# A Fourier stage with six feature tiles a batch, four of 128 tokens and two of packed rests, in place of eight of 72

## The chip, the cores and the metric

One core of a Trainium2 chip. The metric is the device time of one execution in microseconds, median of three.

## The reference

Three blocks in a row on 8 batches of 576 tokens with 512 features. The change touches the Fourier part of the third.

```python
x = linear_attention(q, k, v)          # softmax over features of q, over tokens of k
x = channel_mix(x, mu_k, mu_r, w_k, w_v, w_r)
X = np.fft.fft(x, axis=1)              # along 576 tokens
X = np.fft.fft(X, axis=2)              # along 512 features
u = x + np.real(X).astype(np.float32)
un = (u - mean(u)) / np.sqrt(var(u) + 1e-06)
out = u + np.maximum(un @ w_ch1, 0.0) @ w_ch2
```

## The kernel before

Stage one computes attention and channel mix batch by batch; stage two, the Fourier stage, runs from about 664 to 813 us; stage three is the MLP on blocks of 512 tokens. Every product in float32 precision is three float32r matmuls of hi and lo parts (`split3`). In the Fourier stage symmetries fold the 576 tokens of a batch into four classes of 144 or 145 token positions (`fold`, split into `g_hi` and `g_lo`). `features` multiplies a tile of positions by the feature tables and leaves `y`, which ScalarE and VectorE split into `y_hi` and `y_lo`; `tokens` multiplies `y` by the token tables, six blocks of 96 tokens a batch, and `turn_x2` transposes x2, loaded into the single buffer `x2T`, to be added. Each class is two feature tiles of 72 or 73 positions. The load of the next `x2T` follows the last transpose of a batch, and the first two transposes of the next batch come after its last two feature tiles.

Of the kernel before, what the change touches and what calls it, by code (L numbers as in the profile page):

```python
# [18 lines left out]
F32 = mybir.dt.float32  # L19
# [5 lines left out]
P = 128  # L25
TOK = 96
# [6 lines left out]
def build(nc, q, k, v, mu_k, mu_r, w_k, w_v, w_r, w_ch1, w_ch2, ident_in, dft_feat, dft_seq, x2_dram, x2f_dram, u_dram, out):  # L33
# [16 lines left out]
    YN = D // 2 + 4  # L50
    MN = D // 2 + 2
    CLS = 4
    TILES = 2 * CLS
    tile_at = [0] + [QT * i + 1 for i in range(1, TILES)]
    tile_len = [QT + 1] + [QT] * (TILES - 1)
    class_at = [0, 2 * QT + 1, HALF + 1, HALF + 1 + 2 * QT, S + 1]
    ORDER = [0, 2, 1, 3]
    NU = 4
    RING = 4
# [62 lines left out]
    two = ExitStack()  # L122
    ND = 8
    feat_hi, feat_lo = (sb(two, f"feat_{x}", [P, 2, 2, YN], F32R) for x in ("hi", "lo"))
    seq_hi, seq_lo = (sb(two, f"seq_{x}", [QT + 1, CLS, 2, HALF], F32R) for x in ("hi", "lo"))
    seq_pad = sb(two, "seq_pad", [P, 480])
    x2fT = sb(two, "x2fT", [P, NC, S])
    tables_at = ExitStack()
    stage_dft = sb(tables_at, "stage_dft", [P, ND, HALF])
    tables_at.close()  # L130
    fold = sb(two, "fold", [P, NC, S + 1])
    ed = sb(two, "ed", [P, 2, NC, HALF + 1])
    kmix_end = sb(two, "kmix_end", [P, 1068])
    x2T = sb(two, "x2T", [P, NC, S])
    ub = sb(two, "ub", [TOK, NU, D])
    x2f_end = sb(two, "x2f_end", [P, 348])
    g_hi, g_lo = (sb(two, f"g_{x}", [P, NC, S + 1], F32R) for x in ("hi", "lo"))
    y_hi, y_lo = (sb(two, f"y_{x}", [QT + 1, TILES, YN], F32R) for x in ("hi", "lo"))
    qs = sb(two, "qs", [TOK, 2, MN])
    ds = sb(two, "ds", [TOK, 2, 2, MN])  # L140
    two.close()
# [30 lines left out]
    for a in range(2):  # L172
        for c in range(2):
            chunks.append((dft_feat[a, c * P:(c + 1) * P, :], feat_hi[:, a, c], feat_lo[:, a, c]))
    for i in range(TILES):
        rows = tile_len[i]
        chunks.append((dft_seq[i, 0:rows, :], seq_hi[0:rows, i // 2, i % 2], seq_lo[0:rows, i // 2, i % 2]))
    DFT_READY = len(chunks)
    def w2(f):
        hi, lo, at = (w2a_hi, w2a_lo, 0) if f < NA else (w2b_hi, w2b_lo, NA) if f < NA + NM else (w2c_hi, w2c_lo, NA + NM)  # L180
# [212 lines left out]
    def fold_class(e, b, c):  # L393
        e.wait_ge(diff_done2 if c > 1 else sum_done, b + 1)
        after(e, g_hi_done, CLS * b)
        after(e, g_lo_done, CLS * b - (CLS - 1 - c))
        x = ed[:, c // 2]
        first = 1 if c == 3 else 0
        count = class_at[c + 1] - class_at[c]
        far = x[:, :, HALF - first:HALF - first - count:-1]  # L400
        e.tensor_tensor(fold[:, :, class_at[c]:class_at[c + 1]], x[:, :, first:first + count], far,
                        ALU.subtract if c in (1, 2) else ALU.add).then_inc(odd_ready if c > 1 else even_ready, 1)

    def x_bank(q):
# [229 lines left out]
    def _(pe):  # L634
# [199 lines left out]
        def fourier(b, last):  # L834
            def turn_x2(q):
                after(pe, u_added, NT * b + (q - 3 if q > 3 else q - 5 if q < 2 else q - 5))
                if q == 0:
                    pe.wait_ge(x2T_in, DMA * (b + 1))
                g, j = q // JT, q % JT
                for c in range(NC):  # L840
                    mm = pe.transpose(x_bank(q)[0:TOK, c * P:(c + 1) * P],  # L841
                                      x2T[:, c, 2 * TOK * j + g:2 * TOK * (j + 1):2], ident[:])
                mm.then_inc(x_full, 1)

            def features(i):
                c, a = i // 2, i // 2 % 2
                if i % 2 == 0:
                    pe.wait_ge(g_hi_done, CLS * b + (c + 1))
                    pe.wait_ge(g_lo_done, CLS * b + (c + 1))
                if i == 2 and b == 0:  # L850
                    pe.wait_ge(x2_made, 8 * B)
                if i in (2, 3):
                    after(pe, ds_ready, NT * b)
                elif i >= 4:
                    pe.wait_ge(y_lo_done, TILES * b + (i - 3))
                else:
                    after(pe, u_added, NT * b - (2 - i))
                rows, tok = tile_len[i], slice(tile_at[i], tile_at[i] + tile_len[i])
                for odd in range(2):
                    of = slice(odd * YN // 2, (odd + 1) * YN // 2)  # L860
                    for k in range(2):
                        mm = split3(y_bank(i)[0:rows, of], g_hi[:, 2 * odd + k, tok], g_lo[:, 2 * odd + k, tok],
                                    feat_hi[:, a, k, of], feat_lo[:, a, k, of], k == 0, k == 1)
                mm.then_inc(y_full, 1)

            def tokens(q):
                g, at = q // JT, slice(q % JT * TOK, (q % JT + 1) * TOK)
                pe.wait_ge(y_lo_done, TILES * b + (4 if q == 0 else TILES))
                if q == 0:
                    after(pe, ds_ready, NT * b - 1)  # L870
                if q >= 2:
                    pe.wait_ge(ds_ready, NT * b + (q - 1))
                for a in range(2):
                    for t in range(2):
                        i = 4 * g + 2 * a + t
                        k = tile_len[i]
                        mm = split3(bank[pq_bank(q) + a][0:TOK, 0:MN], seq_hi[0:k, 2 * g + a, t, at], seq_lo[0:k, 2 * g + a, t, at],
                                    y_hi[0:k, i, 0:MN], y_lo[0:k, i, 0:MN], t == 0, t == 1)
                mm.then_inc(pq_full, 1)

            for i in range(TILES):
                features(i)
                if i >= TILES - 2 and b > 0:
                    turn_x2(i - (TILES - 2))
            for q in range(NT):
                if last and q == NT - 1:
                    turn(0, range(1))
                tokens(q)
                if q == 0 and b == 0:
                    turn_x2(0)  # L890
                    turn_x2(1)
                if 1 <= q < NT - 1:
                    turn_x2(q + 1)
            if last:
                turn(0, range(1, NJ))
# [53 lines left out]
    def _(act):  # L949
# [102 lines left out]

        def split_fold(b, c):
            after(act, y_full, TILES * b)
            of = slice(class_at[c], class_at[c + 1])
            act.wait_ge(odd_ready if c > 1 else even_ready, 2 * b + (c % 2 + 1))
            act.copy(g_hi[:, :, of], fold[:, :, of]).then_inc(g_hi_done, 1)

# [70 lines left out]
        def fourier(b, last):  # L1129
            def q_copy(q):  # L1130
                act.wait_ge(pq_full, NT * b + (q + 1))
                after(act, ds_ready, NT * b + (q - 1))
                act.copy(qs[:, q % 2], bank[pq_bank(q) + 1][0:TOK, 0:MN]).then_inc(q_copied, 1)

            for i in range(TILES):
                act.wait_ge(y_full, TILES * b + (i + 1))
                k = tile_len[i]
                act.copy(in_order(y_hi[0:k, i]), by_columns(y_bank(i)[0:k])).then_inc(y_hi_done, 1)
                if i == 6 and 1 <= b <= IN_FOURIER - DFT_READY:
                    chunk_hi(DFT_READY + b - 1)  # L1140
                if last and i == 3:
                    roots(0)
            for q in range(NT):
                if last and q == NT - 1:
                    act.wait_ge(g_lo_done, CLS * B)
                    turn_hi(0, range(1))
                q_copy(q)
                if not last and q < CLS:
                    split_fold(b + 1, q)
            if last:  # L1150
                turn_hi(0, range(1, NJ))
# [25 lines left out]
    def _(dve):  # L1177
# [333 lines left out]
        def fourier(b, last):  # L1511
            for i in range(TILES):
# [9 lines left out]
                    norm(0, i)  # L1522
                if last and i in (4, 5):
                    norm(0, i - 1)
                if i == 7 and 1 <= b <= IN_FOURIER - DFT_READY and b % 2 == 1:
                    chunk_lo(DFT_READY + b - 1)
            for q in range(NT):
                if last and q == NT - 1:
# [52 lines left out]
    def _(pool):  # L1581
# [90 lines left out]


        def fold_lo(b, c):
            of = slice(class_at[c], class_at[c + 1])
            pool.wait_ge(g_hi_done, CLS * b + (c + 1))
            pool.tensor_tensor(g_lo[:, :, of], fold[:, :, of], g_hi[:, :, of].bitcast(F32),
                               ALU.subtract).then_inc(g_lo_done, 1)
# [10 lines left out]
                    fold_lo(b + 1, c)  # L1689

        wait_full(pool, last_use("gate1", 3))
        for c in range(CLS):
            fold_lo(0, c)
        fold_features(2 * B - 1)
# [13 lines left out]
def tables(seq, feat):  # L1708
# [13 lines left out]
    cols = 2 * np.arange(feat // 4 + 2)[None, :]  # L1722
    feat_t = np.stack([np.concatenate([wave(fn, n * cols, feat), wave(fn, n * (cols + 1), feat)], 1) for fn in (np.cos, np.sin)])
    q = seq // 8
    seq_t = np.zeros((8, q + 1, seq // 2))
    for i in range(8):
        start, rows = [0, q + 1, 0, q, 0, q, 1, q + 1][i], q + 1 if i == 0 else q
        t = np.arange(start, start + rows)[:, None]
        m = wave((np.cos, np.sin)[i // 2 % 2], t * (2 * np.arange(seq // 2)[None, :] + i // 4), seq)
        seq_t[i, 0:rows] = np.where((t == 2 * q) & (i // 2 in (0, 3)), m / 2, m)  # L1730
    return {"identity": np.eye(128, dtype=np.float32), "dft_feat": feat_t.astype(np.float32),
            "dft_seq": seq_t.astype(np.float32)}

# [17 lines left out]
```

## Time and profile before

| | |
|---|---|
| median of 3 | 1619.42 us (1619.39 to 1628.5) |
| profiled execution | 1621.44 us, span 1619.6 us |
| granted TensorE clock, mean | 0.998 |
| TensorE busy | 1569.1 us (97%), 9744 matmuls |
| VectorE / ScalarE / GpSimd busy | 701.9 / 522.1 / 361.6 us |
| TensorE idle from 655 to 812 us, waiting for the load of x2T | 3.5 us, in 5 waits |

Matmuls are pipelined: one is shown as 0.23 us long when the next starts 0.065 us later, so a rate is read from starts, not from durations. The chain of waits follows the work that ended last back from instruction to releaser.

### The profile page before, as it was taken

How to read it: one execution, taken by the hardware profiler on the slowest of the kernel's cores; microseconds unless marked ns; L12 is line 12 of the kernel's file. 1: busy time of each engine (PE TensorE's matmuls, PEld its weight loads, DVE VectorE, ACT ScalarE, POOL GpSimd, SP SyncE). 2: the span in 40 equal slices, each digit the busy share in tenths (PEclk: the TensorE clock that was granted, in tenths of full speed). 3: DMA queues.
4: the chain of work that ended last, by engine and by line, in shares of the span. 5: the costliest groups of instructions: out<-in, count | busy, mean ns of one | idle time of the engine just before them, and what ended most of it. 6: DMA issues, size and time to landing. Idle time of an engine off the chain costs nothing.

```text
span 1619.6 us, 25854 instructions
## 1 busy us (share of the span) xinstructions
PE 1569.1 (97%) x9744; PEld 1412.3 (87%) x9744; DVE 701.9 (43%) x1345; ACT 522.1 (32%) x984; POOL 361.6 (22%) x221
## 2 busy tenths in 40 slices
PE   4799999999999999999999999999999999999998
PEld 4799999999999999999988888888888888888887
DVE  6656464646464644688843223131212222221311
ACT  4555455554545454344432111111111111111110
POOL 3435151524252425666422000000000000000000
PEclk9999999999999999999999999999999999999999
DMA  9550414142323123466550202010010202020100
GB/s 190 118 118 30 118 38 108 51 95 62 89 69 78 51 56 101 150 217 192 185 182 27 78 1 78 0 63 15 13 65 0 78 0 78 0 78 0 52 1 26
DMA packets 163901, 119.48 MB, mean 74 GB/s; under 512 B 119109, under 2 KB 136710, under 8 KB 161798
## 3 DMA queue, kind: packets, MB, share of 16 engines
q1 hardware_dynamic: 162790, 118.73, 25.5%
q8 instruction: 36, 0.59, 0.1%
q10 hardware_dynamic: 1056, 0.00, 0.0%
q14 instruction: 19, 0.16, 0.0%
HBM read 80.96 MB, written 37.75 MB: 73 GB/s over the span
## 4 chain that ended last, share of the span: by engine, by line
PE 84%; DVE 5%; DMA 3%; POOL 2%; issue 2%; ACT 2%; SPq 1%; DVEq 0%; ACTq 0%; POOLq 0%
PE bank L339 26%; PE bank L341 26%; PE bank L340 26%; DMA x2T<-x_scratch 3%; PE bank L688 2%; PE bank L715 1%; POOL xk_lo L1607 1%; POOL xr_lo L1602 1%; PE bank L841 1%; PE bank L831 1%; PE bank L701 1%; DVE kmix L1184 1%; DVE qmax L1236 1%; DVE kmix L1182 1%; ACT xr_hi L981 0%
## 5 line engine op out<-in xcount | busy, mean ns | idle before, releaser
L1558 DVE SCALAR_TENSOR_TENSOR h_lo<-bank,h_hi 128x512 fp32r<-128x512 f32 x144 | 99.6, 691 | 565.4 <-ACT h_hi L1161 565.4
L1161 ACT ACTIVATE h_hi<-bank 128x512 fp32r<-128x512 f32 x144 | 86.2, 598 | 657.9 <-PE bank L341 657.9
L339 PE MATMUL bank<-unT_hi,w_hi 128*128 128x512 f32 x576 | 224.2, 389 | 1.7 <-DVE unT_lo L1508 1.7
L341 PE MATMUL bank<-unT_hi,w_lo 128*128 128x512 f32 x576 | 224.1, 389 | 0.0
L340 PE MATMUL bank<-unT_lo,w_hi 128*128 128x512 f32 x576 | 224.1, 389 | 0.0
L339 PE MATMUL bank<-sq_hi,wv_hi 128*128 128x288 f32 x512 | 161.5, 316 | 6.0 <-DVE sq_lo L1362 5.8
L339 PE MATMUL bank<-xk_hi,wk_hi 128*128 128x288 f32 x512 | 158.6, 310 | 8.2 <-DVE sq_lo L1362 6.5
L341 PE MATMUL bank<-xk_hi,wk_lo 128*128 128x288 f32 x512 | 152.0, 297 | 0.0
L340 PE MATMUL bank<-xk_lo,wk_hi 128*128 128x288 f32 x512 | 151.9, 297 | 0.0
L341 PE MATMUL bank<-sq_hi,wv_lo 128*128 128x288 f32 x512 | 151.5, 296 | 0.0
L340 PE MATMUL bank<-sq_lo,wv_hi 128*128 128x288 f32 x512 | 151.4, 296 | 0.0
L1367 DVE SCALAR_TENSOR_TENSOR bank<-bank,relu 128x288 f32<-128x288 f32 x128 | 59.1, 462 | 168.9 <-ACT relu L1014 168.6
L339 PEld LDWEIGHTS bank<-unT_hi,w_hi 128*128 128x128 f32 x576 | 108.1, 188 | 24.3 <-DVE unT_lo L1508 2.0
L341 PEld LDWEIGHTS bank<-unT_hi,w_lo 128*128 128x128 f32 x576 | 108.1, 188 | 22.5
L340 PEld LDWEIGHTS bank<-unT_lo,w_hi 128*128 128x128 f32 x576 | 108.1, 188 | 22.4
L339 PEld LDWEIGHTS bank<-xk_hi,wk_hi 128*128 128x128 f32 x512 | 96.5, 189 | 13.3 <-DVE sq_lo L1362 10.5
L339 PEld LDWEIGHTS bank<-sq_hi,wv_hi 128*128 128x128 f32 x512 | 96.6, 189 | 11.6 <-DVE sq_lo L1362 9.5
L1602 POOL TENSOR_TENSOR xr_lo<-rmix,xr_hi 128x1152 fp32r<-128x1152 f32 x15 | 39.9, 2659 | 269.6 <-ACT xr_hi L981 269.6
L340 PEld LDWEIGHTS bank<-sq_lo,wv_hi 128*128 128x128 f32 x512 | 96.7, 189 | 1.7
L340 PEld LDWEIGHTS bank<-xk_lo,wk_hi 128*128 128x128 f32 x512 | 96.8, 189 | 0.8
L341 PEld LDWEIGHTS bank<-xk_hi,wk_lo 128*128 128x128 f32 x512 | 96.5, 188 | 0.0
L341 PEld LDWEIGHTS bank<-sq_hi,wv_lo 128*128 128x128 f32 x512 | 96.3, 188 | 0.0
(191 smaller groups left out, 3560.9 us busy)
## 6 DMA issues: line engine op xcount, KB each, us to landing
kn<-in_k SPq DMA_DIRECT2D x64, 144.0 KB, 3.3
vn<-in_v SPq DMA_DIRECT2D x64, 144.0 KB, 3.7
x_scratch<-x2o SPq DMA_DIRECT2D x64, 144.0 KB, 2.0
x2f_scratch<-x2f SPq DMA_DIRECT2D x32, 288.0 KB, 2.6
x2fT<-x2f_scratch SPq DMA_DIRECT2D x8, 1152.0 KB, 7.3
x2T<-x_scratch SPq DMA_DIRECT2D x8, 1152.0 KB, 7.2
u_scratch<-ub SPq DMA_DIRECT2D x48, 192.0 KB, 2.6
un<-u_scratch SPq DMA_DIRECT2D x9, 1024.0 KB, 7.6
```

The costliest lines, as they stand in the source:

```text
L339: nc.tensor.matmul(out_, l_hi, r_hi, start=first, stop=False)
L340: nc.tensor.matmul(out_, l_hi, r_lo, start=False, stop=False)
L341: return nc.tensor.matmul(out_, l_lo, r_hi, start=False, stop=last)
L688: mm = pe.matmul(misc(u)[:, c * KV:(c + 1) * KV], kn[:, t, 4 * g + 2 * c:4 * g + 2 * c + 2, :].rearrange("p h d -> p (h d)"), vn[:, t, 2 * ...
L701: mm = pe.transpose(misc(u)[:, c * TOK:(c + 1) * TOK], qn[:, t, 2 * c:2 * c + 2, :].rearrange("p h d -> p (h d)"), ident[0:TOK, 0:TOK])
L715: pe.matmul(misc(u)[:, 0:HALF + 1], kvn[:, c], qT[:, c, h * HALF:(h + 1) * HALF + 1], start=True, stop=True).then_inc(misc_full[u[0]], 1)
L831: mm = pe.transpose(turn_bank(n, j)[:, c * P:(c + 1) * P], un[:, j, c * P:(c + 1) * P], ident[:])
L841: mm = pe.transpose(x_bank(q)[0:TOK, c * P:(c + 1) * P], x2T[:, c, 2 * TOK * j + g:2 * TOK * (j + 1):2], ident[:])
L1161: act.activation(h_hi[:, f % RING], bank[4 + f % 2][:], ACT.Relu).then_inc(h_hi_done, 1)
L1367: dve.scalar_tensor_tensor(out=bank[4 + f % 2][:, 0:HALF], in0=bank[4 + f % 2][:, 0:HALF], scalar=0.0, in1=relu1[:], op0=ALU.max, op1=ALU. ...
L1558: dve.scalar_tensor_tensor(out=h_lo[:, f % RING], in0=bank[4 + f % 2][:], scalar=0.0, in1=h_hi[:, f % RING].bitcast(F32), op0=ALU.max, op1 ...
L1602: pool.tensor_tensor(xr_lo[:, h], rmix[:, h], xr_hi[:, h].bitcast(F32), ALU.subtract).then_inc(xr_lo_done, 1)
```

## The change

A class of 144 or 145 positions becomes one tile of 128 and a rest of 16 or 17. The rests of classes 0 and 2 share one tile, those of 1 and 3 another, at columns 0 and 32 with zeros between, so a batch has six feature tiles of 12 matmuls. A token block still has 12 matmuls: for each of two classes three over 128 rows and three over the 16 or 17 rows of its rest. The two packed tiles need two classes each, so feature tiles 1 to 3 wait for more classes than before. GpSimd fills the gaps with zeros once.

```diff
-    TILES = 2 * CLS
-    tile_at = [0] + [QT * i + 1 for i in range(1, TILES)]
-    tile_len = [QT + 1] + [QT] * (TILES - 1)
-    class_at = [0, 2 * QT + 1, HALF + 1, HALF + 1 + 2 * QT, S + 1]
+    MAIN, LEFT = P, 32
+    TILES = CLS + 2
+    class_len = [2 * QT + 1] + [2 * QT] * (CLS - 1)
+    rest = [n - MAIN for n in class_len]
+    PAIR = 2 * MAIN + LEFT + rest[2]
+    class_at = [a * PAIR + g * (MAIN + LEFT) for g in range(2) for a in range(2)]
+    GW = 2 * PAIR
+    MAINS, LEFTS = [0, 1, 4, 5], [2, 3]
+    tile_at = [0, PAIR, MAIN, PAIR + MAIN, MAIN + LEFT + rest[2], PAIR + MAIN + LEFT + rest[3]]
+    tile_len = [MAIN, MAIN, LEFT + rest[2], LEFT + rest[3], MAIN, MAIN]
...
             def features(i):
-                c, a = i // 2, i // 2 % 2
-                if i % 2 == 0:
-                    pe.wait_ge(g_hi_done, CLS * b + (c + 1))
-                    pe.wait_ge(g_lo_done, CLS * b + (c + 1))
+                a = i % 2
+                if i < CLS:
+                    pe.wait_ge(g_hi_done, CLS * b + (i + 1))
+                    pe.wait_ge(g_lo_done, CLS * b + (i + 1))
+                if i == 2:
+                    pe.wait_ge(g_lo_done, CLS * b + CLS - 1)
...
                 for a in range(2):
-                    for t in range(2):
-                        i = 4 * g + 2 * a + t
-                        k = tile_len[i]
-                        mm = split3(bank[pq_bank(q) + a][0:TOK, 0:MN], seq_hi[0:k, 2 * g + a, t, at], seq_lo[0:k, 2 * g + a, t, at],
-                                    y_hi[0:k, i, 0:MN], y_lo[0:k, i, 0:MN], t == 0, t == 1)
+                    c = 2 * g + a
+                    i, part = MAINS[c], slice(0, MAIN)
+                    split3(bank[pq_bank(q) + a][0:TOK, 0:MN], seq_hi[part, c, at], seq_lo[part, c, at],
+                           y_hi[part, i, 0:MN], y_lo[part, i, 0:MN], True, False)
+                    i, part = LEFTS[a], slice(LEFT * g, LEFT * g + rest[c])
+                    mm = split3(bank[pq_bank(q) + a][0:TOK, 0:MN], seq_hi[part, CLS + a, at], seq_lo[part, CLS + a, at],
+                                y_hi[part, i, 0:MN], y_lo[part, i, 0:MN], False, True)
...
         wait_full(pool, last_use("gate1", 3))
+        for a in range(2):
+            pad = slice(a * PAIR + MAIN + rest[a], a * PAIR + MAIN + LEFT)
+            pool.memset(g_hi[:, :, pad].bitcast(F32), 0.0)
+            pool.memset(g_lo[:, :, pad].bitcast(F32), 0.0)
```

## Rows read from the trace of the kernel before

**Rows 1.** Chain of waits, 655 to 812 us: start, length, what.
```profile
736.61 7.15 DMA x2T<-x_scratch
743.89 0.66 PE bank L841 x4
...
754.94 7.88 DMA x2T<-x_scratch
```

**Rows 2.** Timeline, 735 to 762 us: start, length, engine, line, operation, idle before.
```profile
736.19 0.36 PE L339 MATMUL bank<-y_hi,seq_hi 72*96 72x258 f32 x1
...
736.39 0.28 PE L340 MATMUL bank<-y_lo,seq_hi 72*96 72x258 f32 x1
...
739.47 0.40 ACT L1138 CAST y_hi<-bank 72x260 fp32r<-72x260 f32 x1 [0.38 <-PE bank L341]
...
740.25 0.40 ACT L1138 CAST y_hi<-bank 72x260 fp32r<-72x260 f32 x1 [0.38 <-PE bank L341]
```

**Rows 3.** Timeline of TensorE in stage one, 100 to 170 us.
```profile
105.33 0.82 PE L701 MATMUL bank<-ident,qn 96*128 96x96 f32 x8
```

More of the change, by code:

```diff
@@ L124, in build @@
     feat_hi, feat_lo = (sb(two, f"feat_{x}", [P, 2, 2, YN], F32R) for x in ("hi", "lo"))
-    seq_hi, seq_lo = (sb(two, f"seq_{x}", [QT + 1, CLS, 2, HALF], F32R) for x in ("hi", "lo"))
-    seq_pad = sb(two, "seq_pad", [P, 480])
+    seq_hi, seq_lo = (sb(two, f"seq_{x}", [P, CLS + 2, HALF], F32R) for x in ("hi", "lo"))
+    seq_pad = sb(two, "seq_pad", [P, 1632])
     x2fT = sb(two, "x2fT", [P, NC, S])
@@ L130, in build @@
     tables_at.close()
-    fold = sb(two, "fold", [P, NC, S + 1])
+    fold = sb(two, "fold", [P, NC, GW])
     ed = sb(two, "ed", [P, 2, NC, HALF + 1])
-    kmix_end = sb(two, "kmix_end", [P, 1068])
+    kmix_end = sb(two, "kmix_end", [P, 944])
     x2T = sb(two, "x2T", [P, NC, S])
@@ L136, in build @@
     x2f_end = sb(two, "x2f_end", [P, 348])
-    g_hi, g_lo = (sb(two, f"g_{x}", [P, NC, S + 1], F32R) for x in ("hi", "lo"))
-    y_hi, y_lo = (sb(two, f"y_{x}", [QT + 1, TILES, YN], F32R) for x in ("hi", "lo"))
+    g_hi, g_lo = (sb(two, f"g_{x}", [P, NC, GW], F32R) for x in ("hi", "lo"))
+    y_hi, y_lo = (sb(two, f"y_{x}", [P, TILES, YN], F32R) for x in ("hi", "lo"))
     qs = sb(two, "qs", [TOK, 2, MN])
@@ L174, in build @@
             chunks.append((dft_feat[a, c * P:(c + 1) * P, :], feat_hi[:, a, c], feat_lo[:, a, c]))
-    for i in range(TILES):
-        rows = tile_len[i]
-        chunks.append((dft_seq[i, 0:rows, :], seq_hi[0:rows, i // 2, i % 2], seq_lo[0:rows, i // 2, i % 2]))
+    for i in range(CLS + 2):
+        rows = MAIN if i < CLS else 2 * LEFT
+        chunks.append((dft_seq[i, 0:rows, :], seq_hi[0:rows, i], seq_lo[0:rows, i]))
     DFT_READY = len(chunks)
@@ L398, in fold_class @@
         first = 1 if c == 3 else 0
-        count = class_at[c + 1] - class_at[c]
+        count = class_len[c]
         far = x[:, :, HALF - first:HALF - first - count:-1]
-        e.tensor_tensor(fold[:, :, class_at[c]:class_at[c + 1]], x[:, :, first:first + count], far,
+        e.tensor_tensor(fold[:, :, class_at[c]:class_at[c] + count], x[:, :, first:first + count], far,
                         ALU.subtract if c in (1, 2) else ALU.add).then_inc(odd_ready if c > 1 else even_ready, 1)
@@ L867, in tokens @@
                 g, at = q // JT, slice(q % JT * TOK, (q % JT + 1) * TOK)
-                pe.wait_ge(y_lo_done, TILES * b + (4 if q == 0 else TILES))
+                if q < 2:
+                    pe.wait_ge(y_lo_done, TILES * b + (4 if q == 0 else TILES))
                 if q == 0:
@@ L1054, in split_fold @@
             after(act, y_full, TILES * b)
-            of = slice(class_at[c], class_at[c + 1])
+            of = slice(class_at[c], class_at[c] + class_len[c])
             act.wait_ge(odd_ready if c > 1 else even_ready, 2 * b + (c % 2 + 1))
@@ L1138, in fourier @@
                 act.copy(in_order(y_hi[0:k, i]), by_columns(y_bank(i)[0:k])).then_inc(y_hi_done, 1)
-                if i == 6 and 1 <= b <= IN_FOURIER - DFT_READY:
+                if i == TILES - 1 and 1 <= b <= IN_FOURIER - DFT_READY:
                     chunk_hi(DFT_READY + b - 1)
@@ L1524, in fourier @@
                     norm(0, i - 1)
-                if i == 7 and 1 <= b <= IN_FOURIER - DFT_READY and b % 2 == 1:
+                if i == TILES - 1 and 1 <= b <= IN_FOURIER - DFT_READY and b % 2 == 1:
                     chunk_lo(DFT_READY + b - 1)
@@ L1674, in fold_lo @@
         def fold_lo(b, c):
-            of = slice(class_at[c], class_at[c + 1])
+            of = slice(class_at[c], class_at[c] + class_len[c])
             pool.wait_ge(g_hi_done, CLS * b + (c + 1))
@@ L1724, in tables @@
     q = seq // 8
[L1725 to L1730, printed above, removed]
+    seq_t = np.zeros((6, 128, seq // 2))
+    for c in range(4):
+        t = np.arange(c == 3, 2 * q + (c in (0, 3)))[:, None]
+        m = wave((np.cos, np.sin)[c % 2], t * (2 * np.arange(seq // 2)[None, :] + c // 2), seq)
+        m = np.where((t == 2 * q) & (c in (0, 3)), m / 2, m)
+        main, left = (m[:128], m[128:]) if c < 2 else (m[-128:], m[:-128])
+        seq_t[c] = main
+        seq_t[4 + c % 2, c // 2 * 32:c // 2 * 32 + len(left)] = left
     return {"identity": np.eye(128, dtype=np.float32), "dft_feat": feat_t.astype(np.float32),
```

## The prediction

> Where the change acts, TensorE looks like the bound, with little idle time, but a loop through a transfer sets the period. x2T has one buffer. After the last transpose of a batch the load of the next x2T is issued, lands about 7.2 us later, and only then can the next batch's first transpose run; the issues at 736.61 and 754.94 us are 18.3 us apart and the chain of waits runs through the load and the transposes at 743.89 us [rows 1]. The feature matmuls fill the time of the load.
>
> A feature tile of twelve matmuls takes 0.78 us, from 739.47 to 740.25 us [rows 2]. Two tiles fewer free 1.56 us of TensorE a batch, 12.5 us over eight batches. But six of the eight tiles, and then four of the six, plus the last token block, run inside the load. The rest of the loop stays: one feature tile, the second transpose, five token blocks of twelve matmuls and their transposes. So from the second batch on I expect the saved time to come back as a longer wait for x2T. Real gains: the first batch, where fewer tiles pass through the copies, at most 1.56 us, and about 1 us in batches that now wait little.
>
> A weight load of 128 columns instead of 72 may pace the short matmuls: eight transposes with 128-column loads take 0.82 us, about 0.08 us each [rows 3], against 0.065 us. That would lengthen the one tile on the loop by 0.2 us, 1.4 us over seven batches, and is otherwise hidden. The sum is about 2 us less.
>
> The strongest way to end slower: token blocks now alternate between matmuls of 128 rows and of 16 or 17, and if each switch costs what the first matmul after transposes loses, 0.20 us to the next instead of 0.12 [rows 2], four switches in some 42 token blocks on the path cost 13 us, and the time is 1631 us.
>
> Predicted: 1617.5 us, range 1613 to 1624; faster by over 1% 0.03, within 1% 0.91, slower by over 1% 0.06.

## The result, and the profile after

The changed kernel is slower.

| | before | after |
|---|---|---|
| median of 6 | 1621.03 us (1619.39 to 1628.5) | 1688.4 us (1664.58 to 1720.26) |
| ratio | | 1.0342, interval 1.0295 to 1.0389 |
| profiled execution | 1621.44 us, span 1619.6 us | 1720.26 us, span 1718.2 us |
| granted TensorE clock, mean | 0.998 | 0.948 in the profiled execution |
| TensorE busy | 1569.1 us, 9744 matmuls | 1675.3 us, 9552 matmuls |

There are 192 matmuls fewer, as the change says, and 106 us more of TensorE busy time. The six times go with the mean granted clock: 1664.58 us at 0.986, 1672.48 at 0.979, 1688.05 at 0.970, 1688.75 at 0.968, 1704.09 at 0.960, 1720.26 us at 0.948. The ratio leaves out the two longest of these runs, so it is not the quotient of the two medians, which is 1.0416.

The table by stretch of the changed kernel: stretch in us, then length, busy time and number of instructions of TensorE, its weight loads, VectorE, ScalarE and GpSimd, the granted clock, the DMA share and GB/s.

```profile
690.00:710.00 20.00, 20.00 (x100) 17.99 (x99) 7.09 (x16) 2.71 (x7) 5.84 (x4) 0.50 0.45 148
710.00:730.00 20.00, 20.00 (x76) 14.85 (x75) 7.73 (x19) 4.68 (x10) 6.23 (x5) 0.50 0.15 46
...
750.00:770.00 20.00, 20.00 (x158) 16.76 (x157) 13.11 (x33) 6.76 (x16) 10.86 (x7) 1.00 0.54 171
770.00:790.00 20.00, 20.00 (x154) 16.27 (x152) 13.66 (x33) 6.51 (x15) 10.87 (x7) 1.00 0.49 161
```

The same table of the kernel before:

```profile
690.00:710.00 20.00, 19.85 (x216) 19.74 (x215) 16.33 (x39) 8.64 (x20) 13.87 (x8) 1.00 0.64 213
...
750.00:770.00 20.00, 18.72 (x202) 18.61 (x201) 16.15 (x38) 8.56 (x21) 13.02 (x8) 1.00 0.65 202
```

TensorE is shown as busy throughout in either kernel, so the busy share tells nothing here. The counts do: 202 to 216 matmuls in 20 us before, 154 to 158 after at the full clock of 2.4 GHz, and 76 to 100 in the stretches where the clock is 0.50, which is 1.2 GHz. Two things have gone wrong: the stage is slower at the full clock, and it loses the full clock in long stretches.

A token block of the changed kernel at full clock, from the timeline of TensorE (start, length, operation):

```profile
754.31 0.36 PE L345 MATMUL bank<-y_hi,seq_hi 128*96 128x258 f32 x1
754.51 0.28 PE L346 MATMUL bank<-y_lo,seq_hi 128*96 128x258 f32 x1
754.62 0.28 PE L347 MATMUL bank<-y_hi,seq_lo 128*96 128x258 f32 x1
754.83 0.37 PE L345 MATMUL bank<-y_hi,seq_hi 16*96 16x258 f32 x1
755.04 0.28 PE L346 MATMUL bank<-y_lo,seq_hi 16*96 16x258 f32 x1
755.16 0.28 PE L347 MATMUL bank<-y_hi,seq_lo 16*96 16x258 f32 x1
755.37 0.36 PE L345 MATMUL bank<-y_hi,seq_hi 128*96 128x258 f32 x1
```

Read the starts. Within a group of three they are 0.12 us apart, as before. From the last of a group to the first of the next it is 0.21 us, and from that one to the second again 0.20 us [rows 2 show 0.20 us only behind transposes]. Each change between 128 rows and 16 thus costs about 0.17 us: a group of three takes 0.53 us instead of 0.36. The transposes of successive blocks start 2.54 us apart, at 753.87 and 756.41 us, instead of 1.88. In the kernel before, the timeline of TensorE has:

```profile
733.95 0.60 PE L841 MATMUL bank<-ident,x2T 128*96 128x128 f32 x4
...
735.83 0.60 PE L841 MATMUL bank<-ident,x2T 128*96 128x128 f32 x4
...
737.59 0.28 PE L341 MATMUL bank<-y_hi,seq_lo 72*96 72x258 f32 x1
737.71 0.23 PE L339 MATMUL bank<-feat_hi,g_hi 128*73 128x130 f32 x1
737.77 0.23 PE L340 MATMUL bank<-feat_lo,g_hi 128*73 128x130 f32 x1
```

There a matmul over 72 rows passes to one over 128 after 0.12 us, and the next follows 0.06 us later: from 72 to 128 rows nothing is lost. The clock of the changed kernel falls for the first time here, in the first token block of the first batch, and a block then takes 4.34 us from transposes to transposes:

```profile
671.29 0.36 PE L345 MATMUL bank<-y_hi,seq_hi 128*96 128x258 f32 x1 [0.60 <-DVE y_lo L1459]
...
672.14 0.34 PE L347 MATMUL bank<-y_hi,seq_lo 17*96 17x258 f32 x1
672.41 0.53 PE L345 MATMUL bank<-y_hi,seq_hi 128*96 128x258 f32 x1
...
679.38 1.10 PE L847 MATMUL bank<-ident,x2T 128*96 128x128 f32 x4
...
683.72 1.10 PE L847 MATMUL bank<-ident,x2T 128*96 128x128 f32 x4
```

The feature tiles of the changed kernel, at full clock again:

```profile
763.54 0.28 PE L345 MATMUL bank<-feat_hi,g_hi 128*128 128x130 f32 x1
763.65 0.27 PE L346 MATMUL bank<-feat_lo,g_hi 128*128 128x130 f32 x1
...
764.58 0.22 PE L345 MATMUL bank<-feat_hi,g_hi 128*48 128x130 f32 x1
764.64 0.22 PE L346 MATMUL bank<-feat_lo,g_hi 128*48 128x130 f32 x1
```

A feature matmul on a tile of 128 starts 0.111 us after the last, one on a packed tile 0.062 us, against 0.065 us before. A batch's features take 48 x 0.111 + 24 x 0.062 = 6.8 us; before, 96 x 0.065 = 6.2 us. The load of x2T, which was in the chain of waits [rows 1], is out of the chain of the changed kernel; the shares of that chain by engine, from the page of the profile:

```profile
PE 90%; DVE 4%; POOL 2%; issue 2%; ACT 1%; SPq 1%; DMA 0%; DVEq 0%; ACTq 0%; POOLq 0%
```

The Trainium skill, "TensorEngine Tiling (Array Packing)", Key Properties, says that changing the tiling mode of the array, not only the tile, drains TensorE.

The Trainium skill, "TensorE: Matmul & The Clock Gate", section on LDWEIGHTS, gives a weight load as its columns divided by 1.2, in ns; by that, 128 columns are an estimated 107 ns, and the 0.111 us from start to start agree. The transposes with 128 weight columns that start about 0.08 us apart [rows 3] do not.

### The profile page after: what moved, and what is told of

Read it like the earlier page. It is cut to its first block, busy times and chain, and to the rows that moved or that the text cites. A ratio compares the mean times of both kernels' runs of the same rounds, so it can differ in the third digit from the quotient of the medians.

```text
span 1718.2 us, 25409 instructions
## 1 busy us (share of the span) xinstructions
PE 1675.3 (98%) x9552; PEld 1475.7 (86%) x9552; DVE 696.4 (41%) x1328; ACT 515.5 (30%) x966; POOL 353.0 (21%) x224
## 4 chain that ended last, share of the span: by engine, by line
PE 90%; DVE 4%; POOL 2%; issue 2%; ACT 1%; SPq 1%; DMA 0%; DVEq 0%; ACTq 0%; POOLq 0%
PE bank L345 29%; PE bank L347 27%; PE bank L346 27%; PE bank L847 2%; PE bank L694 2%; PE bank L721 1%; POOL xk_lo L1618 1%; POOL xr_lo L1613 1%; PE bank L837 1%; PE bank L707 1%; DVE qmax L1247 1%; DVE kmix L1193 1%; DVE kmix L1195 1%; ACT xr_hi L992 0%; SPq L478 0%
```

## Experiments

Between them the runs take the change apart: wide feature tiles without narrow rests, narrow rests without wide tiles, the same matmuls with half the changes of row count, and rests of another row count. All medians are set against 1621.84 us (18 runs) or, for the last, 1621.7 us (7 runs) of the kernel before.

### Rests over 80 rows

```diff
-    tile_len = [MAIN, MAIN, LEFT + rest[2], LEFT + rest[3], MAIN, MAIN]
+    WIDE = 80
+    tile_len = [MAIN, MAIN, WIDE, WIDE, MAIN, MAIN]
...
-                    i, part = LEFTS[a], slice(LEFT * g, LEFT * g + rest[c])
+                    i, part = LEFTS[a], slice(0, WIDE)
...
-        seq_t[4 + c % 2, c // 2 * 32:c // 2 * 32 + len(left)] = left
+        seq_t[4 + c, c // 2 * 32:c // 2 * 32 + len(left)] = left
```

> The changed kernel, but the rest matmuls of the token blocks run over 80 rows, the rows of the other classes met by zeros in the token table, so that no matmul of a token block has fewer than 80 rows; the two packed feature tiles are 80 positions wide. Theory (each change between 128 rows and 16 or 17 rows delays the next matmul by about 0.08 us at either end of a group of three, and the clock falls because of it): matmuls of a block start 0.12 us apart again, a block with its transposes takes 1.88 us as before, the granted clock stays near 1.00, and the time is about 1623 us; the 128-column feature tiles, 0.111 us a matmul, stay and cost at most one tile's 0.56 us a batch on the path. Rival (the wide feature tiles, or having six of them, slow the stage and bring the clock down): 1645 us or more with a clock under 0.99.

Measured: 1626.43 us (1623.2 to 1628.35), ratio 1.0017 (0.9999 to 1.0036), clock 0.998. The timeline of TensorE and, in the second fence, the chain of waits:

```profile
733.93 0.60 PE L848 MATMUL bank<-ident,x2T 128*96 128x128 f32 x4
...
734.61 0.28 PE L348 MATMUL bank<-y_hi,seq_lo 128*96 128x258 f32 x1
734.73 0.28 PE L346 MATMUL bank<-y_hi,seq_hi 80*96 80x258 f32 x1
734.85 0.28 PE L347 MATMUL bank<-y_lo,seq_hi 80*96 80x258 f32 x1
...
735.81 0.60 PE L848 MATMUL bank<-ident,x2T 128*96 128x128 f32 x4
```

```profile
719.73 7.03 DMA x2T<-x_scratch
...
738.48 7.30 DMA x2T<-x_scratch
757.49 7.46 DMA x2T<-x_scratch
```

From 128 to 80 rows nothing is lost: starts are 0.12 us apart and the block with its transposes takes 1.88 us. With that the load of x2T is back in the chain, 18.75 to 19.0 us from issue to issue in these rows against 18.3 us [rows 1]; the one wide feature tile on the loop, 1.34 us instead of 0.78, is an estimated 0.56 us of that. Six tiles, wide ones among them, cost some 5 us, which is at the edge of the noise, and no clock. The rival falls.

### The kernel before, its second tiles cut to 17 rows

```diff
-                        k = tile_len[i]
+                        k = tile_len[i] if t == 0 else 17
```

> The kernel before with its eight feature tiles, but in each class the second tile's three token matmuls take only its first 17 rows; the other 55 rows' contribution is left out. Theory (row changes): a block with its transposes grows from 1.88 to about 2.5 us, the batch period from 18.3 to about 21.6 us at full clock, the time to about 1644 us at full clock and more where the clock falls. Rival (wide feature tiles): within 3 us of the kernel before, clock near 1.00.

This kernel leaves out what the other rows of the second tiles contribute. Measured: 1715.46 us (1712.86 to 1718.23), ratio 1.0566 (1.0516 to 1.0615), clock 0.949. The timeline of TensorE where the clock falls:

```profile
731.52 0.68 PE L841 MATMUL bank<-ident,x2T 128*96 128x128 f32 x4
731.96 0.36 PE L339 MATMUL bank<-y_hi,seq_hi 73*96 73x258 f32 x1
...
732.50 0.35 PE L339 MATMUL bank<-y_hi,seq_hi 17*96 17x258 f32 x1
...
733.02 0.43 PE L339 MATMUL bank<-y_hi,seq_hi 72*96 72x258 f32 x1
...
733.82 0.53 PE L339 MATMUL bank<-y_hi,seq_hi 17*96 17x258 f32 x1
...
734.70 1.10 PE L841 MATMUL bank<-ident,x2T 128*96 128x128 f32 x4
```

Groups of three start 0.52 to 0.54 us apart, then 0.80 and 0.88 us once the clock is at 1.2 GHz, with no wait of TensorE shown in between. Narrow matmuls put into an otherwise unchanged kernel give both effects; wide feature tiles are not needed for either.

### Matmuls of 128 rows first

```diff
                 for a in range(2):
                     c = 2 * g + a
                     i, part = MAINS[c], slice(0, MAIN)
...
                            y_hi[part, i, 0:MN], y_lo[part, i, 0:MN], True, False)
+                for a in range(2):
+                    c = 2 * g + a
                     i, part = LEFTS[a], slice(LEFT * g, LEFT * g + rest[c])
```

> The changed kernel, with the same matmuls in another order: in each token block the six matmuls of 128 rows of both classes first, then the six of 16 or 17 rows, so two changes of the row count a block instead of four. Theory (cost per change): a block with its transposes takes about 2.2 us at full clock instead of 2.54, the batch period about 20.1 instead of 22.1 us, and the time is about 1633 us at full clock, more where it falls. Rival (cost per matmul of few rows, however ordered): 2.54 us and 1647 us or more, as the changed kernel.

Measured: 1636.0 us (1633.05 to 1637.89), ratio 1.0075 (1.0054 to 1.0096), clock 0.994. The transposes of successive blocks in the timeline, and two stretches of the table by stretch:

```profile
739.27 0.68 PE L847 MATMUL bank<-ident,x2T 128*96 128x128 f32 x4
...
741.47 0.68 PE L847 MATMUL bank<-ident,x2T 128*96 128x128 f32 x4
```

```profile
670.00:690.00 20.00, 19.39 (x139) 17.11 (x137) 15.03 (x32) 6.17 (x14) 14.78 (x9) 0.91 0.64 215
690.00:710.00 20.00, 20.00 (x170) 18.08 (x169) 14.45 (x35) 7.43 (x17) 10.89 (x8) 1.00 0.58 192
```

A block takes 2.20 us with two changes instead of 2.54 with four, 0.17 us a change. The number of narrow matmuls is the same, so the delay belongs to the change. In the Fourier stage of the profiled execution the clock now falls only at the first batch, to a mean of 0.91 in that stretch.

### Rests over 49 rows

The first experiment with one number changed:

```diff
-    WIDE = 80
+    WIDE = 49
```

> As the run with rests over 80 rows, but over 49 rows, the whole of a packed tile, with zeros in the token table for the other class. It tells what of the row count counts. If any matmul of fewer rows than some count between 49 and 80 is run by the array in another way, with a delay at each change to and from 128 rows, the time and the block are as in the changed kernel: 2.54 us a block with its transposes at full clock, 1647 us or more, clock under 0.99. If only very few rows (16 or 17) delay, it is as with 80 rows: 1.88 us, about 1626 us, clock near 1.00.

Measured: 1648.22 us (1647.94 to 1650.74), ratio 1.0169 (1.0152 to 1.0186), clock 0.996. Timeline of TensorE, and a stretch of the table:

```profile
742.17 0.28 PE L348 MATMUL bank<-y_hi,seq_lo 128*96 128x258 f32 x1
742.38 0.35 PE L346 MATMUL bank<-y_hi,seq_hi 49*96 49x258 f32 x1
742.58 0.28 PE L347 MATMUL bank<-y_lo,seq_hi 49*96 49x258 f32 x1
742.70 0.27 PE L348 MATMUL bank<-y_hi,seq_lo 49*96 49x258 f32 x1
742.90 0.36 PE L346 MATMUL bank<-y_hi,seq_hi 128*96 128x258 f32 x1
```

```profile
730.00:750.00 20.00, 20.00 (x158) 16.62 (x156) 13.55 (x32) 7.03 (x16) 8.90 (x7) 1.00 0.51 173
```

The delays are all there: 0.20 to 0.21 us at each change and behind it, 2.54 us a block. But the clock stays. Each of the two expectations was half right: 49 rows are delayed like 16, and yet keep the clock. So the theory's second half, that the clock falls because of the delays alone, falls too: with the same starts at full clock, the mean clock was 0.948 to 0.986 with rests over 16 or 17 rows and 0.996 to 0.998 with rests over 49. This run was on another chip than the three runs above; that the narrow rests lose the clock on that chip too was not tried. It also gives an estimate of what the changed kernel would take at full clock, 1648 us. Since the kernel before loses nothing from 72 rows to 128, the row count from which the change is free lies above 49 and at most at 72.

## Why the prediction was wrong

The main cause of the slower time is the narrow rests of the token blocks. Matmuls over 16 or 17 rows alternate with matmuls over 128, and this acts twice. Each change of row count delays TensorE by about 0.17 us, and with so few rows TensorE loses its full clock. In steps of one change each: the six feature tiles with rests over 80 rows, 1626.4 us; rests over 49 rows, which adds the delays at full clock, 1648.2 us; rests over 16 or 17 rows, which adds the falls of the clock, 1688.4 us. Against 1621.8 us before, that is 5 us for the feature tiles, hardly clear of the noise, 22 us for the delays and 40 us for the clock, which is 16 to 72 us in the single executions. The delays are shown by their starts in the timeline. What brings the clock down is shown only in part: fewer delays and wider rows each kept it up, but the run over 49 rows, on which the part of the rows rests, was on another chip than the other experiments.

- **The bound before, a loop through the load of x2T: right.** The prediction said that the load, 7.2 us from its issue, with the blocks and transposes behind it sets the period, so that time freed in the features comes back as waiting. With rests over 80 rows the loop is in the chain of waits again, about 19 us from issue to issue, and TensorE waits for the load 7 times, 4.1 us in all.
- **1.56 us of TensorE freed a batch: wrong.** It took two tiles fewer at an unchanged pace. A matmul whose weights have 128 columns starts 0.111 us after the last, not 0.065, so six tiles take 6.8 us where eight took 6.2. The prediction did ask whether 128 weight columns would be slower, but took 0.08 us a matmul from transposes in stage one and called the rest hidden; those are plain float32 transposes with 96 moving columns, and their pace did not carry over. The tile on the loop grew by 0.56 us instead of 0.2, worth 4 us in seven batches.
- **The token blocks unchanged: the step that failed.** The sum took twelve matmuls a block for twelve, whatever their rows. Only the sentence on the slow side had the change of row count, at 0.08 us each, 13 us, and 6 chances in 100. It had half the price: a change delays the first matmul and, by as much, the one behind it, 0.17 us in all. Four in a block make 0.66 us, 1.88 us become 2.54, and the loop leaves the load and becomes TensorE's own: six blocks of 2.54 us and 6.8 us of features are an estimated 22.1 us a batch, and with rests over 49 rows, at full clock, a batch takes 22.1 us and TensorE never waits for the load. With the matmuls of 128 rows put first, two changes a block are left, a block takes 2.20 us, and the kernel 1636.0 us.
- **The clock: not in the prediction at all.** It took the granted clock of 0.998 for granted. In the changed kernel it is 0.50 in long stretches of the Fourier stage, where a block takes 4.34 us. The first fall comes in the first token block of the first batch, behind feature matmuls without a gap, a wait of 0.60 us and five token matmuls. How much of the time it is low differs between executions of the same program, and the times go with it, from 1664.58 us at a mean clock of 0.986 to 1720.26 us at 0.948. Easing either the delays or the narrow rows gave nearly all of it back: with the same delays and rests over 49 rows the mean is 0.996; with the same narrow matmuls and half the changes it is 0.994. The kernel before with its second tiles cut to 17 rows, which leaves out the rest of their contribution, has 0.949 and takes 1715.46 us, so the wide feature tiles are not needed for the fall.

From which row count the change is free was not tried between 49 rows, which pay, and 72, which in the kernel before do not. How rows and delays together decide on the clock stays open.

The Trainium skill, "TensorEngine Tiling (Array Packing)", Tiling Modes, lists a mode of row tiles of 64 and one of 32 rows beside the full 128. That 49 rows pay for the change and 72 and 80 do not agrees with it; that these matmuls change the mode, and that a drain is what delays them, no run here shows.

## What to carry to other kernels

Fewer matmuls need not be a saving when matmuls of two row counts come in turn: count the changes of row count between neighbours, and the columns of the weights, before counting matmuls. In this kernel remainders padded with zeros to 80 rows were cheaper (1626.4 us) than run exactly at 16 or 17 (1688.4 us), and with narrow ones run together, so that fewer changes are paid, it took 1636.0 us; neither was faster than the even tiles of 72 rows before (1621.8 us). Where TensorE is shown as busy throughout, compare matmuls per stretch and the granted clock.

## What the runs showed of the hardware

- Going between 128 rows and 16, 17 or 49 rows, the start from the last matmul to the next and from that to the one behind it are about 0.20 us each instead of 0.12 at full clock; between 128 rows and 80, and from 72 to 128, there is no such delay.
- A matmul with 130 moving columns starts every 0.062 us with 48 weight columns, every 0.065 with 72, every 0.072 with 80 and every 0.111 with 128, at full clock: the moving columns are the same, so the slower pace comes with the wider weights.
- TensorE can lose its clock with no pause in its work that the profile shows: with the kernel before cut to 17 rows in its second tiles it fell at 733 us, amid token matmuls without a wait. With the same starts, rests over 16 or 17 rows brought the mean clock to 0.948 to 0.986, rests over 49 rows left it at 0.996 to 0.998.
